# One-batch token tiles in two pieces of 288 from the second expert group on, and a reordered first phase with spread softmax units

**Profile.** The page is one execution under the profiler, slowest core; times in us unless marked ns, Lnnn a source line. Parts: engine busy times, 40 slices in busy tenths (PEclk is TensorE's granted clock), DMA queues, the critical chain, the costliest instruction groups (busy, mean ns, idle before and its releaser), DMA issues.

```text
span 1143.8 us, 14601 instructions
## 1 busy us (share of the span) xinstructions
PE 1117.2 (98%) x5769; PEld 957.9 (84%) x5769; DVE 709.0 (62%) x1229; ACT 420.5 (37%) x795; POOL 1.6 (0%) x7
## 2 busy tenths in 40 slices
PE   7698999999999999999999999999999999999998
PEld 5476688888888888888888888888888888888887
DVE  6756855455455555545454555478877786877666
ACT  3222333233232333333332333245454444545343
POOL 0000000000000000000000000000000000000000
PEclk9898999999999999999999999999999999999999
DMA  9321010100101101101101001000000100000011
GB/s 365 128 84 42 19 56 19 38 19 31 44 2 38 37 1 37 38 2 38 37 1 56 19 19 38 19 19 19 34 4 19 37 19 19 18 1 1 37 74 56
DMA packets 11905, 45.25 MB, mean 40 GB/s; under 512 B 1344, under 2 KB 1344, under 8 KB 10432
## 3 DMA queue, kind: packets, MB, share of 16 engines
q1 hardware_dynamic: 11840, 44.34, 10.9%
HBM read 39.62 MB, written 4.72 MB: 39 GB/s over the span
## 4 chain that ended last, share of the span: by engine, by line
PE 93%; DVE 5%; issue 1%; ACT 1%; DVEq 0%
PE bank L564 11%; PE bank L566 11%; PE bank L565 11%; PE bank L554 6%; PE bank L556 6%; PE bank L555 6%; PE bank L658 6%; PE bank L656 6%; PE bank L665 6%; PE bank L657 6%; PE bank L667 6%; PE bank L666 6%; PE bank L491 1%; PE bank L492 1%; PE bank L493 1%; PE bank L447 1%
## 5 line engine op out<-in xcount | busy, mean ns | idle before, releaser
L564 PE MATMUL bank<-down_hi,part_hi 128*128 128x512 f32 x576 | 227.8, 396 | 1.6 <-DVE acc L1096 1.6
L566 PE MATMUL bank<-down_hi,part_lo 128*128 128x512 f32 x576 | 226.1, 393 | 0.0
L565 PE MATMUL bank<-down_lo,part_hi 128*128 128x512 f32 x576 | 225.9, 392 | 0.0
L803 ACT ACTIVATE part_hi<-bank 128x384 fp32r<-128x384 f32 x192 | 94.2, 491 | 321.6 <-PE bank L556 321.5
L1086 DVE SCALAR_TENSOR_TENSOR part_lo<-bank,part_hi 128x384 fp32r<-128x384 f32 x192 | 106.9, 557 | 125.6 <-ACT part_hi L803 125.5
L554 PE MATMUL bank<-a_hi,wp_hi 128*128 128x384 f32 (+1 forms) x512 | 157.6, 308 | 6.8 <-issue 3.6
L556 PE MATMUL bank<-a_hi,wp_lo 128*128 128x384 f32 (+1 forms) x512 | 156.7, 306 | 0.0
L555 PE MATMUL bank<-a_lo,wp_hi 128*128 128x384 f32 (+1 forms) x512 | 156.4, 305 | 0.0
L1002 DVE TENSOR_TENSOR wp_lo<-bank,wp_hi 64x512 fp32r<-64x512 f32 x112 | 77.1, 689 | 101.1 <-ACT wp_hi L763 99.3
L564 PEld LDWEIGHTS bank<-down_hi,part_hi 128*128 128x128 f32 x576 | 109.0, 189 | 26.7 <-issue 3.3
L566 PEld LDWEIGHTS bank<-down_hi,part_lo 128*128 128x128 f32 x576 | 108.8, 189 | 23.2
(11 more groups left out here) (100 smaller groups left out, 1444.7 us busy)
## 6 DMA issues: line engine op xcount, KB each, us to landing
stage<-weights SPq DMA_DIRECT2D x44, 512.0 KB, 3.3
qT<-q_t SPq DMA_DIRECT2D x4, 1152.0 KB, 8.1
vS<-v_s SPq DMA_DIRECT2D x4, 1024.0 KB, 6.2
kT<-k_t SPq DMA_DIRECT2D x3, 1152.0 KB, 5.5
out<-acc SPq DMA_DIRECT2D x3, 1024.0 KB, 4.3
raw_rows<-weights SPq DMA_DIRECT2D x4, 512.0 KB, 10.3
out<-acc SPq DMA_DIRECT2D x6, 256.0 KB, 2.2
kT<-k_t SPq DMA_DIRECT2D x2, 576.0 KB, 4.8
```

Source lines behind the costliest of these rows:

```text
L564: nc.tensor.matmul(to, s_hi, w_hi, start=(f == 0), stop=False)
L565: nc.tensor.matmul(to, s_hi, w_lo, start=False, stop=False)
L566: mm = nc.tensor.matmul(to, s_lo, w_hi, start=False, stop=(f == SLICES - 1))
```

**Old kernel.**

- time, median of 3 runs: 1146.23 us
- the profiled execution's own time: 1145.64 us
- its span in the trace: 1143.8 us
- TensorE (PE) busy: 1117.2 us, 98%
- VectorE (DVE) busy: 709.0 us, 62%
- ScalarE (ACT) busy: 420.5 us, 37%
- mean granted clock of TensorE: 0.993
- chain that ended last: PE / DVE / issue / ACT: 93% / 5% / 1% / 1%

**Computes.**

```python
# attention: q, k, v (4, 8, 576, 64), p (4, 8, 32, 64)
p_packed = sm_attn(p, k, v)             # 32 packed keys per head
out = sm_attn(q, p_packed, p_packed)    # softmax over those 32 keys
x = out.transpose(0, 2, 1, 3).reshape(2304, 512)
# experts: 4 of 512 -> 1024 -> 512, dense, weighted by probabilities
p = domain_probs / (domain_probs.sum(-1, keepdims=True) + 1e-09)
for e in range(4):
    out += p[:, e:e + 1] * (np.maximum(x @ w1[e], 0.0) @ w2[e])
# dense layer 512 -> 2048 -> 512
h = x @ w_in
return (h - np.tanh(h)) @ w_out
```

**Patch.** From the second expert group on, a tile is one batch of 576 tokens, and its up matmuls come in two pieces of 288 columns, through three rotating banks (5 to 7); even batches have 4 blocks of 128 down, odd ones 5 (the 64 tokens left over of the even batch join the odd one's). All four products of a weight half are formed in one batch, all four weight rows of the next group are split in batch 1, and 8 instead of 12 blocks are turned for the dense layer before it begins, the other ten in its first three tiles (4, 3, 3 instead of 2, 2, 2). The first group keeps its tiles of 384.

In the first phase a batch's attention takes 12 half-step stages instead of 10: scores, shifts and normalisations of its three units come in every second stage. The folded product's remainder moves one stage ahead. GpSimd makes the identity first and then clears `p_diag`, `ppt_hi` and `ppt_lo`, of which VectorE cleared the latter two before; VectorE copies `p_diag` before it clears the pads of `vS`. The warm-up has 18 transposes instead of 14.

```diff
-WARM_UP = 14
+WARM_UP = 18
-FIRST_STAGE = {1: -2, 2: 10, 3: 20}
-STAGES_OF_BATCH = 10
+FIRST_STAGE = {1: -2, 2: 10, 3: 22}
+STAGES_OF_BATCH = 12
-ROW_STEP = 16
+ROW_STEP = 17
-EARLY_TURNS = 3 * (TILES - FIRST_TURN_TILE)
-FFN_TURNS = 3
+EARLY_TURNS = 2 * WIDE_BLOCKS
+FFN_TURNS = (WIDE_BLOCKS, REST_BLOCKS, REST_BLOCKS)
+PIECE = SEQ // 2
+BATCH_UPS = 2 * SLICES
+H_BANKS = 3
...
# gpsimd
-            nc.gpsimd.memset(p_diag[:], 0.0).then_inc(zeroed, 1)
             nc.gpsimd.memset(ident[:], 0.0).then_inc(zeroed, 1)
...
+            for part in (p_diag, ppt_hi, ppt_lo):
+                nc.gpsimd.memset(part[:].bitcast(F32), 0.0).then_inc(zeroed, 1)
# tensor, attention_stage
-                if i in (6, 7):
-                    scores2(b, i - 5)
+                if i in (7, 9):
+                    scores2(b, (i - 5) // 2)
# tensor, expert_tile
+                for n in range(BATCH_UPS):
+                    if n >= H_BANKS:
+                        pe.wait_ge(h_split, ups + n - H_BANKS + 1)
+                    f, piece = n // 2, n % 2
+                    up_part(b, f, piece * PIECE, PIECE, bank[:, h_bank(n), 0:PIECE]).then_inc(up_done, 1)
+                pe.wait_ge(block_added, blocks)
                 for f in range(SLICES):
-                    pe.wait_ge(h_split, step - SLICES + f + 1)
-                    up(tile, f, bank[:, H_BANK + f, 0:TILE])
...
+                    pe.wait_ge(h_split, ups + 2 * f + 2)
...
+                    for at_bank, column in batch_blocks(b):
+                        down(par, f, at_bank, part_hi[f][:, column:column + P], part_lo[f][:, column:column + P])
# scalar, attention_stage
+                if i in (5, 7, 9):
+                    exp2(b, (i - 5) // 2)
-                if i in (7, 8, 9):
-                    a2_high(b, i - 7)
-                if i in (5, 6, 7):
-                    exp2(b, i - 5)
+                if i in (6, 8, 10):
+                    a2_high(b, (i - 6) // 2)
# vector, start
-            for part in (ppt_hi, ppt_lo):
-                nc.vector.memset(part[:].bitcast(F32), 0.0)
# vector, attention_stage
-                if i in (5, 6, 7):
-                    shift2(b, i - 5)
-                if i in (7, 8, 9):
-                    a2_low(b, i - 7)
-                if i == 8:
+                if i in (8, 9, 11):
+                    a2_low(b, {8: 0, 9: 1, 11: 2}[i])
+                if i in (5, 7, 9):
+                    shift2(b, (i - 5) // 2)
+                if i in (6, 8, 10):
+                    normalise2(b, (i - 6) // 2)
+                if i == 7:
                     first_low(b)
-                if i in (6, 7, 8):
-                    normalise2(b, i - 6)
# vector, expert groups
+            def piece_low(group, b, n):
+                f = n // 2
+                dve.wait_ge(h_hi_done, ups_before(group, b) + n + 1)
+                for column, first, width in part_columns(b, n % 2):
+                    to = slice(column, column + width)
+                    ins = nc.vector.scalar_tensor_tensor(out=part_lo[f][:, to],
+                                                         in0=bank[:, h_bank(n), first:first + width],
+                                                         scalar=0.0, in1=part_hi[f][:, to].bitcast(F32),
+                                                         op0=ALU.max, op1=ALU.subtract)
+                ins.then_inc(h_split, 1)
...
+                for b in range(BATCH):
+                    for n in range(BATCH_UPS):
+                        piece_low(group, b, n)
...
+                    if b == 1:
+                        for row in range(SLICES):
+                            weight_row_low(group + 1, row)
+                    add_tile(group, b)
```

More of the change, by code:

```diff
@@ L65 @@
 WIDE_H_BANK = (6, 7, 4, 5)
-FIRST_TURN_TILE = 2
-EARLY_TURNS = 3 * (TILES - FIRST_TURN_TILE)
-FFN_TURNS = 3
+EARLY_TURNS = 2 * WIDE_BLOCKS
+FFN_TURNS = (WIDE_BLOCKS, REST_BLOCKS, REST_BLOCKS)
+PIECE = SEQ // 2
+MAIN_BLOCKS = SEQ // P
+TAIL = SEQ - MAIN_BLOCKS * P
+PAIR_BLOCKS = 2 * SEQ // P
+BATCH_UPS = 2 * SLICES
+GROUP_UPS = BATCH * BATCH_UPS
+H_BANKS = 3
 SMALL_H = 2.0 ** -6
@@ L74, in stages_at, with part_columns, batch_blocks @@
             if (WRITTEN_OUT if b == 1 else 0) <= half_step - f < STAGES_OF_BATCH]
+def part_columns(batch, piece):
+    if batch % 2 == 0:
+        return [(piece * PIECE, 0, PIECE)]
+    if piece == 0:
+        return [(MAIN_BLOCKS * P + TAIL, 0, TAIL), (0, TAIL, PIECE - TAIL)]
+    return [(PIECE - TAIL, 0, PIECE)]
+def batch_blocks(batch):
+    main = [(j, j * P) for j in range(MAIN_BLOCKS)]
+    return main if batch % 2 == 0 else [(MAIN_BLOCKS, MAIN_BLOCKS * P)] + main
 def pieces(tile):
@@ L134, in build_program @@
         hb = WIDE * 4
-        hp = TILE * 4
-        part_hi = [sb(f"part_hi{i}", "hidden", i * hp, [P, TILE], F32R) for i in range(SLICES)]
-        part_lo = [sb(f"part_lo{i}", "hidden", (SLICES + i) * hp, [P, TILE], F32R) for i in range(SLICES)]
+        fb = TILE * 4
+        first_hi = [sb(f"first_hi{i}", "hidden", i * fb, [P, TILE], F32R) for i in range(SLICES)]
+        first_lo = [sb(f"first_lo{i}", "hidden", (SLICES + i) * fb, [P, TILE], F32R) for i in range(SLICES)]
+        columns = MAIN_BLOCKS * P + 2 * TAIL
+        part_hi = [sb(f"part_hi{i}", "hidden", i * columns * 4, [P, columns], F32R) for i in range(SLICES)]
+        part_lo = [sb(f"part_lo{i}", "hidden", (SLICES + i) * columns * 4, [P, columns], F32R)
+                   for i in range(SLICES)]
         h_hi = [sb(f"h_hi{i}", "hidden", i * hb, [P, WIDE], F32R) for i in range(SLICES)]
@@ L196, in build_program @@
         WP_BANK = [(6, 7), (3, 5)]
-        FIRST_H_BANK, H_BANK, WP_LATER_BANK = 6, 3, 7
+        FIRST_H_BANK, H_BANK, WP_LATER_BANK = 6, 5, MAIN_BLOCKS
         o = 0
@@ L278, in ffn_steps_before, with ups_before @@
             return (group - MOE_GROUPS) * WIDE_STEPS + tile * SLICES
[L280 to L283, removed]
+        def ups_before(group, batch):
+            return GROUP_STEPS + (group - 1) * GROUP_UPS + batch * BATCH_UPS
+        EXPERT_UPS = ups_before(MOE_GROUPS, 0)
         def first_block(tile):
@@ L288, in first_block, with ffn_blocks_before, blocks_before @@
             return tile * WIDE_BLOCKS
[L290 to L293, removed]
+        def ffn_blocks_before(group, tile):
+            return group * ALL_BLOCKS + first_block(tile)
+        def blocks_before(group, batch):
+            return group * ALL_BLOCKS + batch // 2 * PAIR_BLOCKS + batch % 2 * MAIN_BLOCKS
         def x_part(tile, width, low, kd):
@@ L306, in x_block, with turns_of, h_bank, weight_products @@
             return x_turned[:, start:start + KD * width].rearrange("p (c t) -> p c t", c=KD)[:, :, j * P:(j + 1) * P]
+        def turns_of(tile):
+            start = EARLY_TURNS + sum(FFN_TURNS[:tile])
+            return range(start, start + FFN_TURNS[tile]) if tile < len(FFN_TURNS) else range(0)
         def turn_bank(i):
-            return WP_LATER_BANK if i < EARLY_TURNS else i % 2
+            for tile in range(len(FFN_TURNS)):
+                if i in turns_of(tile):
+                    return i - turns_of(tile)[0]
+            return WP_LATER_BANK if i < PAIRS else h_bank(BATCH_UPS - H_BANKS)
+        def h_bank(n):
+            return H_BANK + n % H_BANKS
         def up_half(group):
             return group % 2 if group >= MOE_GROUPS else 0
[L314 to L326, removed]
+        def weight_products(group, batch):
+            if batch == 0:
+                return group, 1
+            if batch == 2 and not (isinstance(group, int) and group + 1 == MOE_GROUPS):
+                return group + 1, 0
+            return None
+        def early_turns(group, batch):
+            if isinstance(group, int) and group + 1 == MOE_GROUPS and batch >= 2:
+                return range(PAIRS * (batch - 2), PAIRS * (batch - 1))
+            return range(0)
         block = ctx.enter_context(nc.Block())
@@ L388, in _ @@
             for t in range(WIDE_TILES):
-                sp.wait_ge(block_added, blocks_before(GROUPS - 1, t + 1))
+                sp.wait_ge(block_added, ffn_blocks_before(GROUPS - 1, t + 1))
                 sp.dma_start(out[:, WIDE_BLOCKS * t:WIDE_BLOCKS * (t + 1), :],
@@ L392, in _ @@
             for i in range(WIDE_TILES * WIDE_BLOCKS, ALL_BLOCKS):
-                sp.wait_ge(block_added, blocks_before(GROUPS - 1, 0) + i + 1)
+                sp.wait_ge(block_added, ffn_blocks_before(GROUPS - 1, 0) + i + 1)
                 sp.dma_start(out[:, i, :], acc[:, i, :]).then_inc(stored, 16)
@@ L398, in _ @@
         def _(pool):
-            nc.gpsimd.memset(p_diag[:], 0.0).then_inc(zeroed, 1)
             nc.gpsimd.memset(ident[:], 0.0).then_inc(zeroed, 1)
-            pool.wait_ge(zeroed, 2)
+            pool.wait_ge(zeroed, 1)
             nc.gpsimd.affine_select(out=ident[:], in_=ident[:], compare_op=ALU.not_equal, fill=1.0, base=0,
                                     pattern=[[-1, P]], channel_multiplier=1).then_inc(ident_ready, 1)
```

(195 more changed lines are left out.)

**Forecast.** TensorE was taken to bound the kernel, without idle time in the expert groups but with waits in the first phase. Sum: 1146 - 11 - 7 + 2, about 1130 us, between 1119 and 1143.

**After the run.** Run time went up by 0.76%.

The changed kernel took 1154.3 us (median of 4 runs, 1153.95 to 1157.38) against 1146.28 us before: a ratio of 1.0076, interval 1.0064 to 1.0088. It is slower by about 8 us. The profiled execution took 1157.38 us, the longest of the four, with a span of 1155.6 us.

The account below looks back on a forecast made before the run.

Parts of the forecast that it names:

- Extra pieces and additions should hide: Expert groups: extra pieces and odd batches' additions in fives should hide, VectorE being about half busy; no cost counted.
- 288 columns cost 298 ns, 11 us saved: Expert groups' up matmuls: 288 columns at about 298 ns, 57.2 us a group against 58.8, 11 us saved in seven.
- The first phase wins 7 us: First phase: spreading softmax units over twelve half-steps should win back about half of TensorE's missed time, 7 us with clock.
- Turned blocks in the dense layer, 1 to 2 us: First dense tile: four turned blocks may cost 1 to 2 us.
- The other side: Strongest slower case: 288 columns cost 306 ns, stretched stages late at tiles 1 and 4 add 5 us: 1151; slower 0.10.

**Why the prediction was wrong.**

**The main cause.** A weight product is the set of three matmuls that folds a quarter of a group's up-projection into the packed values. The change forms all four products of a batch in that batch's four down slices, through one bank. A product's bank comes free after ScalarE's 1.21 us, VectorE's 1.41 us and about 0.3 us of hand-over, some 2.9 us; the down slice between two products lasts 2.73 us. Three times a batch TensorE waits, and the first matmul after each wait is followed 0.33 us later instead of 0.23: about 1.05 us a batch. After the last product, VectorE starts the four additions late, the next batch's pieces queue behind them, and its up matmuls take 7.33 us instead of 6.36. In 13 such batches that is about 26 us, against a gain of 14 in the up matmuls themselves. With two alternating banks for the products the kernel took 1142.5 us instead of 1154.3; with the products also issued one slice earlier, 1130.5 us, 1.3% below the kernel before, with the same pieces and piece banks.

**"Extra pieces and additions should hide": the step that failed.** The prediction argued from VectorE's mean share of busy time, about one half, and from three banks that give each piece the time of two others; it put no hand-over in microseconds against the work between its two ends. The costs it used, 0.3 to 0.39 us a matmul, would not have shown the loss either, as matmuls start every 0.13 to 0.23 us: a piece is 0.79 us of TensorE's time, not 1.8, and a slice of four blocks is 2.73 us, not 4.7, in which 2.9 us of hand-over would have fitted. The products' chain, which is where the time went, it did not mention at all: before, 18 down matmuls, 4.08 us, lay between two products, and the change leaves 12 of them, 2.73 us. What it did name hides: the up matmuls of a batch that follows additions in fives take their 6.36 us, and three banks hold nothing up where no product comes ahead of the additions.

**"288 columns cost 298 ns, 11 us saved": the sign and about the size were right, for a wrong reason.** The profile's row of 288-column matmuls shows 297 ns, but that is the time from a matmul's start to its end, not what it costs in a stream. By starts, a group's up matmuls cost 96 x 174 + 96 x 111 = 27.4 us before and 192 x 132 = 25.4 after: 2.0 us a group, 14 in seven. The row means gave 1.6 and 11. That they agree is luck: the mean of 192 columns was 81% of that of 384, its cost 64%. Once no hand-over was in the way, the seven groups took 16.6 us less than before; of the other 2.6 us the four blocks that are no longer turned there make up 1.6 to 1.9, and the remainder stays open.

The Trainium skill, "TensorE: Matmul & The Clock Gate", section "Single matmul latency", gives the duration of a single bf16 matmul as (398 + N)/2.4 ns on the full clock; its section "Back-to-back issue gap" keeps the spacing apart from that. For 288 columns the first gives an estimate of 286 ns; the trace of these float32r matmuls has 297. The second gives, by its formula for an isolated matmul, N/2.4 + 2.5, an estimate of 122.5 ns; the trace has 132. The same section gives about 131 ns at 512 columns for a sustained stream of weight loads and matmuls; here 512 columns are spaced 227 ns, and the measurement decides.

**"The first phase wins 7 us": less than half of it came.** With the first phase alone changed the kernel took 1143.9 us, 2.7 below before. The wait for the packed keys fell from 4.7 to 1.4 us, two waits of 3.6 and 2.4 us before up matmuls went, and by the sixth step this kernel was 10.5 us ahead. But TensorE then reached the second half of the third batch's scores before VectorE and ScalarE had done with the first half (a wait of 3.9 us), and the same in the fourth batch (4.0 us); later an addition stood behind softmax work and held it for 2.9 us. The forecast counted what the spreading takes away and nothing for what it moves: from 28 us to the second group TensorE's waits add up to 17.0 us before and 15.5 after. 3.9 us of lead were left in the trace of the first phase alone. In the profiled execution of the whole change nothing was left: after the first of the 4 us gaps and after the 2.9 us gap the granted clock fell to its lower level, 1.2 GHz, for part of the time, as the view of stretches shows,

```profile
56.00:70.00 14.00, 10.06 (x42) 0.63 0.24 86
70.00:136.00 66.00, 59.52 (x372) 0.97 0.11 37
136.00:146.00 10.00, 8.09 (x29) 0.66 0.33 105
```

(length, PE busy, PEclk, DMA share, GB/s); and while it fell again after the second gap here, with the first phase alone the stretch from 136 to 146 us ran at 1.00. The four traces with this first phase begin the second group at 161.9, 164.0, 165.8 and 166.4 us, so one trace does not settle its gain; the 2.7 us are from the medians.

**"Turned blocks in the dense layer, 1 to 2 us": right.** The dense layer took 1.9 us more, four more blocks at about 0.41 us each being most of it; that four fewer blocks are turned in the last expert group was not counted.

**The other side** was named with 306 ns for 288 columns and stretched stages late at tiles 1 and 4, 5 us, 1151 us in all. 288 columns showed 297 ns, and of late stages there was one wait of 0.6 us, at tile 1; that the whole came out near 1151 us is chance. The time went where the prediction said that it hides.

**What to carry to other kernels.**

When work that hands a buffer through other engines is moved closer together, add up the whole way of one hand-over (here 1.21 + 1.41 + 0.3 us) and lay it against the work that TensorE has between two, counted by matmul starts and not by mean durations. If it does not fit, a second bank breaks the hand-over, and issuing the products a slice earlier frees the engine that does the next stage's work. The Trainium skill, "Perfetto Trace Analysis", section "Matmuls", says this of the banks: independent matmul groups should rotate through different PSUM banks so that emptying one overlaps the next. The runs agree: the second bank alone was worth 12 us.

**What the runs showed of the hardware.**

The idle time shown before these matmuls is less than what is lost. The 13 waits for `part_lo`, the up pieces' remainder on VectorE, read 9.2 us with two product banks, but removing them took 12.6 us off the seven groups; the idle time before the products reads 2.5 us, and removing those waits took off 14.0. At one wait for `part_lo` the next matmul starts 1.00 us after the one before it, where 0.13 is usual, and its successor 0.24 us later: 0.98 us are lost, of which the view counts 0.70 as idle. The rest lies in the shown duration of the matmul before (0.29 us) and in a longer first matmul after (0.40 us). At the products a wait of some tenths of a microsecond shows almost only as a longer first matmul (463 ns against 393).

Matmuls of 192 columns were spaced 111 ns, more than the line from 512 (227) over 384 (174) and 288 (132) leads to, about 92 ns. Transposes of 128 columns, another kind of work, came four in 0.41 us, 103 ns each. So narrow pieces save less than their columns; what sets this no run here separates.
